# Pair products within halves of a chunk, and rows that attend in quadrants of the array

### What does this kernel compute?

```python
# attention: B, H, S, D = 4, 8, 768, 48
for t in range(S):
    cur = einsum('bhd,bhe->bhde', u * k[t], v[t])
    y[t] = einsum('bhd,bhde->bhe', r[t], state + cur)
    state = w[t][..., None] * state + einsum('bhd,bhe->bhde', k[t], v[t])
x = y as (3072, 384)
# two layers, d_ff = 2048
x = g1(x @ w_in)  @ w_out     # g1: 0 below -1, h above 1, (h+1)^2/4 between
x = g2(x @ w2_in) @ w2_out    # g2: h above 0, exp(h)-1 below
```

### Which lines change?

- Scores are kept in two arrays. `near` has pairs of steps that lie in the same half of a chunk (step s modulo 64 on partitions, 64 columns for a head); `cross` has pairs from the first half to the second, which only the last level makes. The fourth quarter of the score matrix, which is zero, is no longer stored.
- In levels 0 to 5 each half of the keys is multiplied with the r of its own half alone. In levels 0 to 4 that is 32 moving columns instead of 64 for each matmul; their number stays. Masks have half the columns, and level 0 is a predicated copy like the others.
- A row attends in matmuls of 64 rows by 64 columns. What comes from partitions 0 to 63 and what comes from 64 to 127 is summed in two banks (`y`, `y_low`), so VectorE adds two results to `ynat`, one after the other. Scores times v are three matmuls for a head instead of two over all 128 rows; the part from the state is four for a pair of heads instead of two.
- `y_low` lies in a bank of the products, so products wait for the second add of the rows before, and rows wait for the masks of the last level before. state_step waits for the first add alone.
- The state is a compact [P, 16, 48] view instead of 96 columns with zero blocks; beside it stay zeros, which one matmul of a pair of heads reads to start the bank. The updates of the state have half the columns.

```diff
-        state = sb("state", [P, B * HP, E2])
+        near, cross = ([a[:, i * NR:(i + 1) * NR] for a in a_] for i in range(2))
+        state_area = sb("state_area", [P, B * HP, E2])
+        state = state_area[:, :, D:E2]
...
+        def low_rows_bank(k, b):
+
+            return g_bank[b] if (k, b) in ((0, 0), (0, 1)) else g_bank[1]
...
-            r = r_[g][a * PAD:(a + 1) * PAD, j * CH:(j + 1) * CH]
-            if l >= NL - 2:
-                return r.rearrange("p (n two m) -> p n two m", two=2, m=2 ** l)[:, :, 1, :]
-            return r.rearrange("p (s n two m) -> p s n two m", s=2, two=2, m=2 ** l)[:, :, :, 1, :]
+            steps = r_[g][a * PAD:(a + 1) * PAD, j * CH + h * HALF:j * CH + (h + 1) * HALF]
+            return steps.rearrange("p (n two m) -> p n two m", two=2, m=2 ** l)[:, :, 1, :]
...
+                if rows_before(k, g, l):
+                    pe.wait_ge(y_copied, rows_before(k, g, l))
...
                         for h in range(2):
-                            out = product_banks(k, g, l)[h * HALF:(h + 1) * HALF, a, j * PAD:(j + 1) * PAD]
-                            last = mm(out.rearrange("p (n m s) -> p s n m", m=2 ** l, s=2),
-                                      keys[:, h * HALF:(h + 1) * HALF], odd_steps(g, l, a, j))
+                            out = product_banks(k, g, l)[h * HALF:h * HALF + rows_, a, j * PAD:j * PAD + HALF // 2]
+                            last = mm(out.rearrange("p (n m) -> p n m", m=m), keys[:, h * HALF:h * HALF + rows_],
+                                      odd_steps(g, l, a, j, h))
...
+                if (k, b) not in ((0, 0), (0, 1)):
+                    before = last_level_at(k, b)
+                    pe.wait_ge(masked[before[1]], masked_after(before[0], before[2]))
+
+                def from_state(i, a, h):
+                    ps, j = slice(a * PAD, (a + 1) * PAD), (b % 2) * HP + i
+                    whole = a == 1 and h == 0
+                    out = (y if a == 0 else y_low)[h * HALF:(h + 1) * HALF, i * E2 + (0 if whole else a * D):i * E2 + (a + 1) * D]
+                    mm(out, r_[g][ps, j * CH + h * HALF:j * CH + (h + 1) * HALF],
+                       state_area[ps, b * HP + i, 0 if whole else D:E2],
+                       start=i == 0, stop=i == HP - 1 and whole, skip_group_check=True)
+
+                def from_steps(i, a, s, h):
                     j = (b % 2) * HP + i
-                    if k > 0:
-                        for h in range(2):
-                            hs, ts = slice(h * HALF, (h + 1) * HALF), slice(j * CH + h * HALF, j * CH + (h + 1) * HALF)
-                            mm(y[hs, i * E2:(i + 1) * E2], r_[g][:, ts], state[:, b * HP + i, :],
-                               start=i == 0, stop=False, skip_group_check=True)
-                    for a in range(2):
-                        n, e = a * GP + j, slice(j * E2 + a * D, j * E2 + (a + 1) * D)
-                        for h in range(2):
-                            hs = slice(h * HALF, (h + 1) * HALF)
-                            last = mm(y[hs, i * E2 + a * D:i * E2 + (a + 1) * D], steps_of_half(g, n, h), v_[g][:, e],
-                                      start=k == 0 and i == a == 0, stop=i == HP - 1 and a == 1,
-                                      skip_group_check=True)
-                            if i == HP - 1 and a == 1:
-                                last.then_inc(y_filled, 1)
+                    hs, n = slice(s * HALF, (s + 1) * HALF), a * GP + j
+                    scores = (near if s == h else cross)[g][hs, n * HALF:(n + 1) * HALF]
+                    last = mm((y if s == 0 else y_low)[h * HALF:(h + 1) * HALF, i * E2 + a * D:i * E2 + (a + 1) * D],
+                              scores, v_[g][hs, j * E2 + a * D:j * E2 + (a + 1) * D], start=k == 0 and i == a == 0,
+                              stop=i == HP - 1 and a == 1, skip_group_check=True)
+                    if i == HP - 1 and a == 1:
+                        last.then_inc(y_filled, 1)
+
+                for i in range(HP + 1):
+                    if k > 0 and i < HP:
+                        from_state(i, 0, 0)
+                        from_state(i, 1, 1)
+                        from_state(i, 0, 1)
+                        from_state(i, 1, 0)
+                    if i:
+                        for a in range(2):
+                            from_steps(i - 1, a, 0, 0)
+                            from_steps(i - 1, a, 1, 1)
+                            from_steps(i - 1, a, 0, 1)
...
-                    pe.wait_ge(y_copied, k * B + b + 1)
+                    pe.wait_ge(y_added, k * B + b + 1)
...
-                        masks[:, l:l + 1, :].broadcast_to([P, 2 * GP, HALF]),
-                        products.rearrange("p (n m) -> p n m", m=m)).then_inc(masked[g], 1)
+                    masks[:, l:l + 1, :].rearrange("p l (n m) -> p l n m", m=m).broadcast_to([P, 2 * GP, HALF // 2 // m, m]),
+                    products.rearrange("p i (n m) -> p i n m", m=m)).then_inc(masked[g], 1)
...
-                dve.wait_ge(y_filled, k * 2 * B + 2 * b + 2)
-                nc.vector.tensor_tensor(ynat[:, b, :], ynat[:, b, :], banks(k, b)[1][:, 0:DM],
+                dve.wait_ge(y_filled, 3 * (k * B + b + 1))
+                nc.vector.tensor_tensor(ynat[:, b, :], ynat[:, b, :], banks(k, b)[1][:, 0:DM], ALU.add).then_inc(y_added, 1)
+                ps = slice(HALF if k == 0 else 0, P)
+                dve.wait_ge(y_added, k * B + b + 1)
+                nc.vector.tensor_tensor(ynat[ps, b, :], ynat[ps, b, :], low_rows_bank(k, b)[ps, 0:DM],
                                         ALU.add).then_inc(y_copied, 1)
...
                 nc.vector.tensor_tensor(s, s, decay, ALU.mult).then_inc(state_decayed, 1)
                 dve.wait_ge(state_decayed, (k - 1) * B + b + 1)
-                for a in range(2):
-                    ps, es = slice(a * PAD, (a + 1) * PAD), slice(a * D, (a + 1) * D)
-                    last = nc.vector.tensor_tensor(s[ps, :, es], s[ps, :, es], ds[ps, :, :], ALU.add)
-                last.then_inc(state_ready, 1)
+                nc.vector.tensor_tensor(s, s, ds, ALU.add).then_inc(state_ready, 1)
```

More of the change, by code:

```diff
@@ L131, in build @@
         ynat_flat = ynat[:, :, :].rearrange("p b n -> p (b n)")
-        state_flat = state[:, :, :].rearrange("p n e -> p (n e)")
+        state_flat = state_area[:, :, :].rearrange("p n e -> p (n e)")
         k_nat_flat = k_nat[:, :, :].rearrange("p b n -> p (b n)")
@@ L143, in build @@
         g_lo = sb("g_lo", [P, 2, TOK], F32R)
-        masks = sb("masks", [P, NL - 2, HALF], I32)
+        masks = sb("masks", [P, NL - 2, HALF // 2], I32)
         ident = sb("ident", [P, P])
@@ L205, in build @@
         y_filled = sem("y_filled")
+        y_added = sem("y_added")
         y_copied = sem("y_copied")
@@ L282, in w2_part @@
             else:
-                raw = (k_nat if kind == "in" else state)[:, :, :].rearrange("p a b -> p (a b)")
+                raw = (k_nat if kind == "in" else state_area)[:, :, :].rearrange("p a b -> p (a b)")
             if kind == "in":
@@ L335, in level_before, with last_level_at, rows_before @@
             return order[order.index((k, g, l)) - 1]
+        def last_level_at(k, b):
+            F = (0 if k < 2 and (k, b) in ROW_START_FIRST else FIRST[k - 1]) + (ROW_START_FIRST.get((k, b), 0) if k < 2 else ROWS[b])
+            return [level_at(i) for i in range(F + 1) if level_at(i)][-1]
+        def rows_before(k, g, l):
+            if k == 0 and g == 0:
+                return 0
+            F = [i for i in range(LAYER_1) if level_at(i) == (k, g, l)][0]
+            return 2 + sum(len(rows_begun(i)) for i in range(min(F, 2 * FT))) + sum(row_at(i) is not None for i in range(2 * FT, F))
         def decays_after(k, l):
@@ L347, in both_levels, with odd_steps @@
             return ap.rearrange("p (n two m) -> p n two m", two=2, m=m)
-        def odd_steps(g, l, a, j):
-            r = r_[g][a * PAD:(a + 1) * PAD, j * CH:(j + 1) * CH]
-            if l >= NL - 2:
-                return r.rearrange("p (n two m) -> p n two m", two=2, m=2 ** l)[:, :, 1, :]
-            return r.rearrange("p (s n two m) -> p s n two m", s=2, two=2, m=2 ** l)[:, :, :, 1, :]
+        def odd_steps(g, l, a, j, h):
+            steps = r_[g][a * PAD:(a + 1) * PAD, j * CH + h * HALF:j * CH + (h + 1) * HALF]
+            return steps.rearrange("p (n two m) -> p n two m", two=2, m=2 ** l)[:, :, 1, :]
         def last_level(k, g, parity):
             products = product_banks(k, g, NL - 1)[parity * HALF:(parity + 1) * HALF, :, 0:GP // 2 * PAD]
-            later = a_[g][0:HALF, :].rearrange("p (a j t s) -> p a j t s", a=2, j=GP, s=2)[:, :, parity::2, :, 1]
+            later = cross[g][0:HALF, :].rearrange("p (a j t) -> p a j t", a=2, j=GP)[:, :, parity::2, :]
             return later, products.rearrange("p a (j t) -> p a j t", t=PAD)
-        def steps_of_half(g, n, h):
```

(82 more changed lines are left out.)

### What did one profiled run look like?

How to read it: one execution, slowest core, us unless ns; L and a number is a source line. 1 busy time by engine, 2 the same in 40 slices (tenths; PEclk the granted TensorE clock), 3 DMA queues, 4 the chain that set the end, 5 groups by cost and what they waited for, 6 DMA issues and landing times.

```text
span 1025.1 us, 23675 instructions
## 1 busy us (share of the span) xinstructions
PE 991.7 (97%) x10376; PEld 812.9 (79%) x10376; DVE 576.1 (56%) x820; ACT 520.3 (51%) x930; POOL 50.3 (5%) x44
## 2 busy tenths in 40 slices
PE   4799899999999999999999999999999999999998
PEld 3788888777777877777778888888888888888886
DVE  6787978777767767776743454533333334333332
ACT  2555355454635353546356775544554454444543
POOL 6940000000000000000000000000000000000000
PEclk9999999999999999999999999999999999999999
DMA  9631123032003202120205000000000000000000
GB/s 330 204 98 69 52 91 110 2 141 79 32 17 125 79 33 98 44 79 33 94 2 216 0 31 31 32 4 28 32 31 1 31 32 31 31 1 1 31 1 31
DMA packets 24694, 61.71 MB, mean 60 GB/s; under 512 B 2448, under 2 KB 6928, under 8 KB 24592
## 3 DMA queue, kind: packets, MB, share of 16 engines
q1 hardware_dynamic: 24592, 60.20, 16.4%
HBM read 50.76 MB, written 9.44 MB: 59 GB/s over the span
## 4 chain that ended last, share of the span: by engine, by line
PE 91%; DVE 6%; issue 2%; ACT 1%; DMA 0%; ACTq 0%; SPq 0%; DVEq 0%
PE down_banks L564 39%; PE up_bank L564 28%; PE g_banks L564 17%; PE y_bank L564 5%; DVE att L1006 3%; PE y_bank L620 1%; PE y_bank L683 1%; DVE att L989 1%; DMA att<-kT_dram 0%; DVE r_nat L1035 0%; DVE up_bank L1101 0%; DVE diagonal L1025 0%; DVE att L982 0%; ACT scratch L879 0%; DVE att L1018 0%
## 5 line engine op out<-in xcount | busy, mean ns | idle before, releaser
L564 PE MATMUL down_banks<-g_hi,wout_lo 128*128 128x512 f32 (+1 forms) x624 | 245.7, 394 | 0.0
L564 PE MATMUL down_banks<-g_hi,wout_hi 128*128 128x512 f32 (+1 forms) x624 | 235.4, 377 | 0.0
L564 PE MATMUL down_banks<-g_lo,wout_hi 128*128 128x512 f32 (+1 forms) x624 | 235.1, 377 | 0.0
L794 ACT CAST g_hi<-scratch 128x512 fp32r<-128x512 f32 (+1 forms) x192 | 115.9, 604 | 202.7 <-PE down_banks L564 122.2
L1077 DVE TENSOR_TENSOR g_lo<-scratch,g_hi 128x512 fp32r<-128x512 f32 (+1 forms) x192 | 128.5, 669 | 106.5 <-ACT g_hi L794 104.8
L564 PE MATMUL up_bank<-x_hi,win_lo 128*128 128x512 f32 (+1 forms) x480 | 181.5, 378 | 3.1 <-DVE g_lo L1077 2.0
L564 PE MATMUL up_bank<-x_lo,win_hi 128*128 128x512 f32 (+1 forms) x480 | 178.6, 372 | 0.0
L564 PE MATMUL up_bank<-x_hi,win_hi 128*128 128x512 f32 (+1 forms) x480 | 178.5, 372 | 0.0
L564 PEld LDWEIGHTS down_banks<-g_hi,wout_lo 128*128 128x128 f32 x624 | 117.4, 188 | 24.5
L564 PEld LDWEIGHTS down_banks<-g_hi,wout_hi 128*128 128x128 f32 x624 | 117.5, 188 | 23.4
L564 PEld LDWEIGHTS down_banks<-g_lo,wout_hi 128*128 128x128 f32 x624 | 117.7, 189 | 19.9
(11 more groups left out here) (96 smaller groups left out, 1075.6 us busy)
## 6 DMA issues: line engine op xcount, KB each, us to landing
att<-rT_dram SPq DMA_DIRECT2D x12, 512.0 KB, 3.7
att<-kT_dram SPq DMA_DIRECT2D x12, 512.0 KB, 5.1
att<-wT_dram SPq DMA_DIRECT2D x12, 512.0 KB, 6.6
r_nat<-rN_dram SPq DMA_DIRECT2D x12, 384.0 KB, 6.7
k_nat<-kN_dram SPq DMA_DIRECT2D x12, 384.0 KB, 7.8
att<-vN_dram SPq DMA_DIRECT2D x12, 384.0 KB, 7.0
x_dram<-r_nat SPq DMA_DIRECT2D x18, 256.0 KB, 2.4
ynat<-x_dram SPq DMA_DIRECT2D x6, 768.0 KB, 4.3
```

The source lines that it names most:

```text
L564: return nc.tensor.matmul(out, lhsT, rhs, start=start, stop=stop, **kw)
L794: return nc.scalar.copy(out, in_)
```

### What were the times without the change?

| | before |
|---|---|
| median of 3 runs | 1026.9 us (1026.41 to 1026.96) |
| the profiled execution | 1026.93 us, span 1025.1 us |
| TensorE matmuls busy | 991.7 us, 97% |
| TensorE weight loads busy | 812.9 us, 79% |
| VectorE busy | 576.1 us, 56% |
| ScalarE busy | 520.3 us, 51% |
| GpSimd busy | 50.3 us, 5% |

### Did it help?

New time over old: 0.9966, so close to no change.

| | before | after |
|---|---|---|
| median of 6 runs | 1026.93 us | 1023.18 us (1022.26 to 1024.62) |
| ratio after / before, 95% interval | | 0.9966 [0.9952, 0.9979] |
| profiled execution, span | 1025.1 us | 1021.5 us |
| TensorE busy, matmul instructions | 991.7 us, 10376 | 989.6 us, 11080 |
| VectorE busy | 576.1 us | 554.2 us |

The kernel is 0.34% faster, 3.75 us by the medians. One run of the kernel before took 1928 us, nearly twice the others, and is left out of the ratio.

The account below looks back on a forecast made before the run. The prediction took TensorE, busy for 97% of the span, to set the end. Its terms, -2 - 4 - 1 + 1, were given as about -6 to -7 us, hence 1020.5 us, range 1005 to 1027.

Parts of the forecast that it names:

- products -2: Products of levels 0 to 4: half the moving columns save 0.04 us per level, 55 times, 2 us.
- rows -4: Rows attending in quadrants: about 1.6 us in place of 1.75 us each, mean gain 0.2 us over 20 rows, 4 us.
- VectorE -1: Masks and state updates half as long on VectorE; TensorE waits just 2.0 us for g_lo, so 1 us comes back.
- new waits +1: In the first tile, rows waiting for the last mask and products for the second add cost about 1 us.
- the shorter moving side is worth little: Levels 0 to 4: 32 moving columns in place of 64 save only 0.04 us of a 1.16 us level.
- loading is the limit: Small matmuls on TensorE: loading 64 stationary columns sets the time, inferred from rows' 32 matmuls taking 1.95 us.
- The rival in which quadrants do not overlap: Rows: 80 instructions take 2.2 us, with 0.5 us of new waits per row; about 1036 us, slower given 0.10.
- TensorE's waits are small and lie mostly in the first 36 us: Whole span: TensorE is busy for 97%, so the change pays only through its own time for small matmuls.
- The first 36 us: nothing gained: Start: first levels run shorter on VectorE, but the first output waits for GpSimd, then two adds of 0.56 us each.

### Why was the prediction right, and which of its steps were not?

The prediction said 1020.5 us (1005 to 1027), faster with a chance of 0.78; the kernel went from 1026.93 to 1023.18 us. Direction and range held. Its sum (products -2, rows -4, VectorE -1, new waits +1) came near by errors that cancel, and that is luck: two of its four terms were several times too small.

**Main cause.** The kernel gains 4.3 us between 153 and 538 us, where TensorE is idle for 0.3 us at most: a state step (the matmuls that update the state for one row) near 538 us starts at 534.53 in place of 538.15 us, and one near 153 us at 153.47 in place of 152.75 us. Of the 4.3 us, 2.5 come from rows that attend in quadrants (the kernel before with only the rows changed gained 2.50 us there) and 1.2 from the products (with only the products changed, 1.24 us). The 0.6 us left were not taken apart. That this gain is not eaten up in the first tile, up to 153 us, is the work of VectorE: the rows' change by itself loses 4.66 us there and takes 1029.05 us, slower than before; the shorter masks and the compact state give 3.9 of these back. With the masked copies of levels 2 to 4 made twice (1.51 us a pair, against 1.30 us for one copy before the change) the changed kernel took 1028.24 us.

**Products: -2 us, measured -1.2 in the timeline, and none in the whole time.** The step "the shorter moving side is worth little" held: 64 instructions with 64 stationary and 32 moving columns took 1.14 us, with 64 and 64 1.16 us, and the products changed alone gave a ratio of 0.9998 [0.9989, 1.0007]. It counted 55 levels, and only the 40 behind 153 us gave something. Its reason, that loading is the limit, was half of the truth. With 32 stationary and 64 moving columns they still took 1.10 us, and only with 32 and 32 0.76 us. The larger of the two sizes sets the pace. The Trainium skill, "TensorE: Matmul & The Clock Gate", section "LDWEIGHTS (loading the stationary operand)", has the load cost by columns and not by rows of the operand. That the columns count, the traces agree where both have 32 moving columns: loads for 64 instructions took 1.80 us with 64 columns and 0.95 us with 32. With 128 rows 32 loads of 64 columns took 1.79 us, with 64 rows 64 loads took 1.80 us: that fits two quadrants loading at a time, and no cheaper load.

**Rows: -4 us, measured -2.5.** The mechanism was right and the size was off. A row takes 1.54 in place of 1.75 us, 0.21 us as forecast; 0.16 us for each row is what reaches the next state step. But it was counted for 20 rows, and only the 16 of chunks 2 to 5 run where TensorE is the limit; the rows in the first tile gave nothing that lasted. The Trainium skill, "TensorEngine Tiling (Array Packing)", section "Key Properties", says that tiles load and multiply in parallel with each other; the trace agrees, with 80 instructions in 1.54 us where 48 took 1.75 us. The rival in which quadrants do not overlap, at 2.2 us a row, did not come; its price of 1036 us was also mis-added, since 0.45 us and 0.5 us of waits for each of 20 rows are 19 us, or about 1046 us.

**VectorE and new waits: -1 and +1 us, measured about -3.9 and at least +3.1.** This is the step that failed. The prediction held that TensorE's waits are small and lie mostly in the first 36 us, and took its wait for one VectorE result, 2.0 us over the span, as a bound on what VectorE can give back or cost. In the kernel before, only 17.3 of TensorE's 33.4 idle us lie in the first 36 us; 11.4 us lie between 36 and 153 us, and 9.1 of them are waits for VectorE, for five different results. So VectorE sets the pace in part of that stretch. Leaving out the second add moved the state step near 153 us from 153.47 to 150.35 us (1020.09 us in all), which is the +3.1; the rows' change alone, second add included, lost 4.66 us, some of it perhaps to TensorE's half speed up to 39.8 us. Against it stand the 3.9 us of masks and state. Both terms are hidden in the 0.72 us that the changed kernel is behind at 153 us.

**The first 36 us: nothing gained, as forecast.** The first output waited for GpSimd until 31.12 us (30.74 before), and three more adds followed in place of one. What was not foreseen: TensorE was idle between them, and from 35.2 to 42 us its granted clock was 0.50, the 1.2 GHz level. With 11 transposes put among those gaps the clock stayed at 1.00 there, and a state step near 79 us came 1.2 us earlier. At 153 us that was gone, and the time, 1022.36 us, does not stand clear of 1023.18 us. So this first stretch is not the reason why the kernel gained less than forecast, as far as these runs can tell. A second stretch, from 48.8 to 52.2 us, was in both kernels, and what it costs stays open.

### What carries over to other kernels?

Before counting a saving on the busiest engine, find the stretches where another engine paces it: there, work added to that engine can cost more than the matmuls give back (seven adds of 0.56 us before 153 us cost 3.1 us, the rows' matmuls gave 2.5 us back), and work taken away pays. The total of a wait for one result is no bound for this; add up all waits for that engine in the stretch (9.1 us here, not 2.0 us). The start of one common instruction in every trace, compared at several points, shows the outcome at once. For small matmuls in quadrants, shrink both operands together, since the larger one sets the pace.

### What did the runs show of the hardware?

- A predicated copy of half the elements was not always shorter. In levels 0 and 1, with runs of 1 and 2 elements, it took 1.29 to 1.34 us for 128x512, as long as the 1.30 us for 128x1024 before; in levels 2 to 4, with runs of 4 and more, 0.70 to 0.76 us. That the length of the runs decides was not tried by itself.
- TensorE's clock fell to 1.2 GHz for 6.8 us after idle gaps of 0.4, 0.6 and 1.2 us between 31.9 and 35.2 us: a granted clock of 0.50 from 35.2 us, and up matmuls of 256 columns 0.21 us apart in place of 0.12 us. In the kernel before, which has the last of these gaps but not the first two, it did not fall.
- In every kernel here the profile shows a granted clock of 1.00 at the start although TensorE runs at half speed. Near 20 us 64 products took 1.93 us in the changed kernel and 1.14 us later (1.99 and 1.16 us before the change). With the rows changed alone, this went on to 39.8 us: up matmuls 0.21 us apart at a granted clock of 1.00. So early in a trace, the durations have to be read, not the clock.
